# Four weight roundings from ScalarE to VectorE, and three low parts one step later on GpSimd

**Trace summary.** The page is one execution under the profiler, slowest core; times in us unless marked ns, Lnnn a source line. Parts: engine busy times, 40 slices in busy tenths (PEclk is TensorE's granted clock), DMA queues, the critical chain, the costliest instruction groups (busy, mean ns, idle before and its releaser), DMA issues.

```text
span 573.0 us, 8610 instructions
## 1 busy us (share of the span) xinstructions
PE 557.3 (97%) x2908; PEld 500.6 (87%) x2908; DVE 468.9 (82%) x758; ACT 352.6 (62%) x606; POOL 275.8 (48%) x273
## 2 busy tenths in 40 slices
PE   7999899999999999999999999989999999999997
PEld 5677789889998999999999999879999998999997
DVE  5899998878875133898988999889999779999881
ACT  6999998999995455654644454536454445544440
POOL 6789998799965655552000003857666520000000
PEclk9999999999999999999999999999999999999999
DMA  6466665445423233335644332031113225536251
GB/s 171 103 157 142 149 158 127 125 137 139 97 65 93 85 112 110 111 110 173 207 136 161 124 99 67 1 110 56 57 55 97 69 84 191 159 119 220 84 170 51
DMA packets 34172, 67.07 MB, mean 117 GB/s; under 512 B 6864, under 2 KB 18768, under 8 KB 34128
## 3 DMA queue, kind: packets, MB, share of 16 engines
q1 hardware_dynamic: 33984, 66.28, 40.4%
q10 hardware_dynamic: 144, 0.23, 0.1%
HBM read 63.70 MB, written 2.80 MB: 116 GB/s over the span
## 4 chain that ended last, share of the span: by engine, by line
PE 82%; DVE 10%; ACT 4%; issue 3%; DMA 1%; DVEq 0%; ACTq 0%
PE mlp_ps L1130 8%; PE mlp_ps L1132 8%; PE mlp_ps L1131 8%; PE o_ps L1130 6%; PE o_ps L1132 6%; PE o_ps L1131 6%; PE probs_t L1104 4%; PE scores L1130 4%; PE scores L1132 4%; PE scores L1131 4%; PE probs_t L1131 4%; PE probs_t L1132 4%; PE probs_t L1130 4%; PE scores L1089 3%; PE scores L1090 3%
## 5 line engine op out<-in xcount | busy, mean ns | idle before, releaser
L560 POOL TENSOR_TENSOR w_lo<-w_raw,w_hi 128x768 fp32r<-128x768 f32 (+1 forms) x62 | 104.3, 1682 | 62.1 <-ACT w_hi L622 61.7
L560 POOL TENSOR_TENSOR w_lo<-s_sum,w_hi 128x384 fp32r<-128x384 f32 x32 | 38.8, 1229 | 114.5 <-ACT w_hi L622 114.5
L622 ACT ACTIVATE w_hi<-s_sum 128x768 fp32r<-128x768 f32 (+1 forms) x64 | 43.4, 684 | 76.7 <-DVE s_sum L881 51.8
L622 ACT ACTIVATE w_hi<-w_raw 128x768 fp32r<-128x768 f32 (+1 forms) x77 | 56.5, 737 | 31.1 <-PE o_ps L1132 15.7
L602 ACT ACTIVATE soft<-soft,neg_max 112x448 f32<-112x448 f32 x96 | 63.8, 677 | 0.5 <-DVE soft L759 0.5
L759 DVE TENSOR_SCALAR_CACHE_REDUCE soft<-soft,neg_abs 112x448 f32<-112x448 f32 x96 | 60.8, 670 | 2.5 <-ACT soft L592 2.2
L1130 PE MATMUL mlp_ps<-x_hi,w_hi 128*128 128x448 f32 x132 | 49.1, 372 | 0.0
L766 DVE TENSOR_TENSOR p_lo<-probs_t,p_hi 112x896 fp32r<-112x896 f32 x37 | 40.3, 1090 | 10.7 <-ACT p_hi L611 10.6
L1132 PE MATMUL mlp_ps<-x_hi,w_lo 128*128 128x448 f32 x132 | 48.2, 366 | 0.0
L1131 PE MATMUL mlp_ps<-x_lo,w_hi 128*128 128x448 f32 x132 | 48.2, 365 | 0.0
L592 ACT ACTIVATE soft<-scores 112x896 f32<-112x896 f32 x47 | 43.7, 930 | 6.1 <-PE scores L1090 6.1
(11 more groups left out here) (238 smaller groups left out, 1749.7 us busy)
## 6 DMA issues: line engine op xcount, KB each, us to landing
w_raw<-w_units SPq DMA_DIRECT2D x120, 384.0 KB, 3.2
q_raw<-qT SPq DMA_DIRECT2D x24, 224.0 KB, 2.8
k_raw<-kT SPq DMA_DIRECT2D x23, 224.0 KB, 2.8
v_raw<-v_rows SPq DMA_DIRECT2D x24, 112.0 KB, 3.8
inv_all<-inv_rows SPq DMA_DIRECT2D x24, 112.0 KB, 3.1
y_t<-y_out SPq DMA_DIRECT2D x12, 224.0 KB, 2.8
inv_rows<-row_inv SPq DMA_DIRECT2D x24, 1.8 KB, 2.6
k_raw<-kT ACTq DMA_DIRECT2D x1, 224.0 KB, 3.4
```

Source lines behind the costliest of these rows:

```text
L560: pool.tensor_tensor(w_part(w_lo, n), w_source(n), f32(w_part(w_hi, n)), ALU.subtract).then_inc(w_lo_pool, 1)
L622: nc.scalar.activation(w_part(w_hi, n), w_source(n), ACT.Copy).then_inc(w_hi_done, 1)
```

**Old kernel.**

| what | value |
|---|---|
| time of the profiled execution | 574.8 us, span 573.0 us |
| busy, share of the span | TensorE 97%, VectorE 82%, ScalarE 62%, GpSimd 48% |
| busy in 54 to 66 us (of 12.00) | TensorE 10.82, VectorE 10.90, ScalarE 11.22, GpSimd 11.78 |
| busy in 66 to 74 us (of 8.00) | TensorE 7.23, VectorE 7.90, ScalarE 8.00, GpSimd 7.83 |
| busy in 84 to 90 us (of 6.00) | TensorE 6.00, VectorE 5.20, ScalarE 4.82, GpSimd 5.77 |
| busy in 104 to 108 us (of 4.00) | TensorE 4.00, VectorE 3.31, ScalarE 3.93, GpSimd 1.69 |
| busy in 108 to 112 us (of 4.00) | TensorE 2.92, VectorE 3.71, ScalarE 3.97, GpSimd 2.74 |
| busy in 112 to 116 us (of 4.00) | TensorE 3.90, VectorE 3.46, ScalarE 4.00, GpSimd 4.00 |
| busy in 124 to 128 us (of 4.00) | TensorE 3.60, VectorE 2.71, ScalarE 3.97, GpSimd 3.63 |
| one rounding of a 128x768 weight on ScalarE | 0.83 us |

**Task.**

```python
# attention, 2 batches x 12 heads x 448 rows x 64
scores = cap * np.tanh(scale * np.matmul(q, k.transpose(0, 1, 3, 2)) / cap)
attn = np.exp(scores - np.max(scores, axis=-1, keepdims=True))
attn = attn / (np.sum(attn, axis=-1, keepdims=True) + 1e-09)
x = np.matmul(attn, v)            # as 896 tokens x 768
# first layer, 768 -> 2048 -> 768
h = x @ w_in
x = np.where(h > 0.0, h, np.exp(np.minimum(h, 0.0)) - 1.0) @ w_out
# second layer, 768 -> 2048 -> 768
h = x @ w_in2
return np.maximum(0.01 * h, h) @ w_out2
```

**Patch.** Weights 3 to 6 are rounded by VectorE, behind its low part of the probabilities in the same step in which ScalarE rounded them, with the wait for the weight's place. GpSimd's low parts of weights 0 to 2 come at the end of steps 13, 17 and 21. The accumulator column that VectorE's rounding writes gets four more places.

```diff
@@ -149,7 +149,8 @@
 
 
 RAW_ROWS, ITEM_RAWS, LAST_READER = raw_tables()
-HI_ON_DVE = list(range(AHEAD))
+
+HI_ON_DVE = list(range(AHEAD + 4))
 LO_ON_DVE = [n for l in range(2) for n in range(GEMM2[l] + PRE, GEMM2[l] + FULL2)]
 LO_ON_POOL = [n for n in range(ITEMS) if n not in LO_ON_DVE]
 
@@ -180,7 +181,7 @@
         cap_col, cap_neg, cap_abs = sb("cap_col", [P, 1]), sb("cap_neg", [P, 1]), sb("cap_abs", [P, 1])
         neg_abs, cap_inv, s_scale = sb("neg_abs", [P, 1]), sb("cap_inv", [P, 1]), sb("s_scale", [P, 1])
 
-        unread = sb("unread", [P, 2 + AHEAD])
+        unread = sb("unread", [P, 2 + len(HI_ON_DVE)])
         neg_max = sb("neg_max", [QT, 2, 2])
         row_sum, row_den, row_inv = sb("row_sum", [QT, 2, NQ]), sb("row_den", [QT, 2, NQ]), sb("row_inv", [QT, 2, NQ])
         ident = sb("ident", [QT, QT])
@@ -576,8 +577,8 @@
                         x_parts(m)
                 if s % 2 == 0 and s // 2 + 2 < NHEAD:
                     split_qk(s // 2 + 2)
-                if s in (12, 16, 20):
-                    split_w((s - 12) // 4)
+                if s in (13, 17, 21):
+                    split_w((s - 13) // 4)
             for n in LO_ON_POOL[units_ending_at(STEPS - 1)[0] + AHEAD:]:
                 split_w(n)
 
@@ -706,7 +707,8 @@
                 if 2 <= s <= SLOTS + 1:
                     p_high(s - 2)
                 for u in units_ending_at(s - 1):
-                    w_high(u + AHEAD)
+                    if u + AHEAD not in HI_ON_DVE:
+                        w_high(u + AHEAD)
             for u in range(units_ending_at(STEPS - 1)[0], FIRST_UNITS):
                 unit(u)
                 if u - MAT_UNITS in (6, 8, 10):
@@ -806,6 +808,8 @@
 
             def w_high(n):
                 dve.wait_ge(*loaded(n))
+                if place_user(n) is not None:
+                    dve.wait_ge(*done(place_user(n)))
                 nc.vector.tensor_scalar(w_part(w_hi, n), w_source(n), 1.0, 0.0, ALU.mult, ALU.add, accum_out=unread[:, 2 + n:3 + n]
                                         ).then_inc(w_hi_dve, 1)
 
@@ -988,6 +992,9 @@
                     hidden(u)
                 if 2 <= s <= SLOTS + 1:
                     p_low(s - 2)
+                for u in units_ending_at(s - 1):
+                    if u + AHEAD in HI_ON_DVE:
+                        w_high(u + AHEAD)
                 if s % 2 == 1 and 0 <= (s - 3) // 2 < NHEAD:
                     invert((s - 3) // 2)
                 if s in (11, 15, 19):
```

**Effect.** About level: a run takes 0.24% less time than it did.

The changed kernel takes 573.25 us (median of 20 runs, 571.89 to 574.77); the kernel before, in its own 20 runs, 574.55 us (573.02 to 575.97). The ratio is 0.9976, with a 95% interval from 0.9968 to 0.9985: 1.3 us faster (0.9 to 1.8 us by the interval). The profiled execution of the changed kernel took 573.4 us, with a span of 571.6 us. One more run of it, at a granted clock of 0.657, took 784.22 us and stands in no ratio.

What follows compares the result with a forecast made beforehand. Early, gapless ScalarE was taken to pace TensorE; late, VectorE's low part of the probabilities to hold its transposes. The sum was 575.2 - 1.1 (early) + 0.6 (late), so 574.7 us, range 573.4 to 575.9.

Steps and rivals of the forecast that it cites:

- within 0.2%: The middle outcome for the whole kernel's time, neither faster nor slower by over 0.2%, given a chance of 0.56.
- the start of the sum: The time of the kernel before from which the forecast counted, 575.2 us.
- the two parts of the sum: Early, low parts one step later, -1.1 us; late, steps 32 to 37, four roundings on VectorE, +0.6 us.
- the early term: Steps 14 and 18: low parts of weights behind v_both remove TensorE's stops, -1.1 us at the end.
- the delay of weight 3: GpSimd's low parts of weights 3 to 6 come about 1.2 us later, still ahead of their products.
- Both stops go: Steps 14 and 18: value weights ready 1.83 us sooner, so TensorE's stops of 1.21 and 1.18 us vanish.
- Not all of it reaches the end: Early steps: ScalarE lost only its waits for late transposes, 0.33 and 0.78 us, so the gain is 1.1 us.
- and TensorE with it: Step 33: VectorE's low part of the probabilities ends about 0.7 us later, delaying TensorE's next transposes too.
- In step 36 ScalarE starts 0.7 us sooner: Step 36: ScalarE starts 0.7 us sooner and a 0.4 us TensorE gap takes up some of the delay.
- Late part in sum: Steps 32 to 37: moving four roundings from ScalarE to VectorE costs +0.6 us, from +0.3 to +1.2.
- is then full again through step 37: After step 36, VectorE has no idle time through step 37.
- The rival on the slower side: VectorE's four roundings each delay transposes by 0.85 us, its full queue eats the early gain: 576.5 us; slower had 0.14.

**Why the prediction was right in its main reason, and wrong in steps behind it and in size.**

The forecast was 574.7 us, 0.5 us under the 575.18 us of the three runs then known, and gave "within 0.2%" the most chance. Measured are 573.25 against 574.55 us in 20 runs each, 0.24% faster (0.15% to 0.32%), and 573.25 us lies 0.15 us below the stated range of 573.4 to 575.9. Of the 1.45 us between forecast and result, 0.65 us (575.2 - 574.55) are the start of the sum, a median of only three runs. The other 0.8 us are the change, -0.5 us forecast against -1.3 us measured: 0.4 us of them are the two parts of the sum judged below (0.26 us early, 0.15 us late), and 0.4 us lie between the 0.91 us that the traces show from step 14 to 40 and the 1.3 us of the medians, without a known cause. What put the time below the range is thus the start of the sum, the early term and this remainder; the step that failed, the delay of weight 3, pushed the other way. The main cause of the gain: GpSimd's low part of a weight stood ahead of the value weights that TensorE needed next, and stopped it for 1.21 us in step 14 and 1.18 us in step 18. With only the low parts one step later the kernel took 573.32 us, against 574.2 us for the kernel before in runs beside it, and the stretch from TensorE's transposes of step 14 to those of step 40 shortened from 94.31 us by 1.37 us; with only the four roundings on VectorE it took 574.82 us, and the stretch grew by 0.34 us.

- **"Both stops go".** Right in the main: the first went altogether, the second shrank to 0.33 us with the whole change.
- **"Not all of it reaches the end": only ScalarE's idle time of 0.33 us and 0.78 us counts, -1.1 us.** This term was mis-sized: the traces show -1.36 us. The reason was right, since 2.39 us of stops brought 1.36 us; the size was off. The idle time in the row counts from the end of the last row, but ScalarE's rows overlap: with the low parts later p_hi of step 18 starts 0.09 us behind the start of the accumulator read ahead of it, whose row is 0.23 us long. The loss is the distance from start to start: from 59.99 to 63.80 us is 3.81 us before, from 59.23 to 62.12 us is 2.89 us after, so 0.92 us and not 0.78 us; moving that one low part alone brought 0.95 us. For step 14 it is 51.26 - 47.88 = 3.38 us against 50.48 - 47.58 = 2.90 us, 0.48 us and not 0.33 us. The Trainium skill, page "Perfetto Trace Analysis", section "DVE / Act Engine Instruction (TENSOR_ADD, Activation, etc)", says that a reported end is when the write is acknowledged, while the next instruction may begin its prefetch at the end of execution; the overlapping rows agree with that.
- **The low parts of weights 3 to 6 come about 1.2 us later on GpSimd, still "ahead of their products", at no cost.** This is the step that failed. It had the delay about right (1.2 us) and took the reader to be further off than it was: VectorE rounds weight 3 only behind its low part of the probabilities, GpSimd's low part of the weight came 1.3 us later, its product was due 0.23 us behind the old end (111.10 and 111.33 us in the kernel before), and TensorE waited 0.93 us for it in step 33.
- **In step 33 VectorE's queue makes the low part of the probabilities about 0.7 us later, "and TensorE with it".** The queue has its price, but not the one that ended last. Counted from the transposes of step 33, VectorE's hidden row came 0.72 us later (3.37 against 2.65 us) and its low part of the probabilities 0.45 us later (3.91 against 3.46 us), and TensorE waited for neither of them. With the products that need weight 3 moved behind the value products, the wait for it was gone and 0.46 us of delay remained, with a recorded wait of 0.40 us for the bank that VectorE reads late. In the changed kernel it lies under the wait for GpSimd. Together steps 32 and 33 cost 0.94 us where 0.7 were counted.
- **In step 36 ScalarE starts 0.7 us sooner, and a TensorE gap of 0.4 us takes up some of the delay.** The reason agrees with the traces, though weight 5 was not moved alone: without its rounding ahead of it ScalarE's p_hi of step 36 started 0.73 us sooner behind the transposes of that step. The size was not: steps 34 to 37 gave back 0.58 us. Here too the idle time in the row is less than the loss, since from start to start the gap was 0.76 us (126.71 to 127.47) where 0.20 us is usual. Late part in sum: +0.94 - 0.58 + 0.09 = +0.45 us, against +0.6 forecast. Cost and give-back were both counted too small, and the errors partly cancelled; those of the two parts of the change pointed the same way, -0.26 us early and -0.15 us late, and the sum was -0.91 us instead of -0.5 us.
- **VectorE "is then full again through step 37".** It was not: from 117.73 to 130.62 us, steps 35 to 37, the changed kernel's VectorE was busy 11.71 of 12.89 us, and TensorE had no gap there. In the kernel before it was busy 2.71 of 4.00 us in 124 to 128 us.
- **The rival on the slower side**, each rounding delaying the transposes by 0.85 us up to 576.5 us, did not happen (and its own terms do not give 576.5 us: four times 0.85 us on 575.2 us are 578.6 us): with weight 3 rounded by ScalarE again and the other three by VectorE, no delay was left in steps 32 and 33 (8.11 us from the transposes of step 32 to those of step 34, against 8.13 before the change and 9.07 with all four on VectorE), and the kernel took 572.27 us against 574.98 us for the kernel before in runs beside it. Only the rounding in step 32 falls ahead of work that TensorE wants at once.

Not settled is the distance between the 0.91 us of the transposes and the 1.3 us of the medians. The interval holds both, and no wait behind step 40 was found that the change could have moved. Behind step 40 alone eight profiled executions differ by 2.8 us (431.1 to 433.9 us), in no order of the changes.

**What to carry to other kernels.**

When an engine with a strict order works for several readers, ask of every item behind which other it stands and when that one's reader needs it: a product wanted in the next step goes ahead of one wanted ten steps later. When a piece of a chain is given to another engine, follow the chain to its end: the rounding holds VectorE for only 0.86 us, but the next link, GpSimd's low part, started 1.3 us later, and its reader had 0.23 us to spare (before the change the low part ended at 111.10 us, and TensorE took it up at 111.33 us). And price a delay by the distance between two starts of the engine that paces the stretch, against the same distance in an undisturbed step, not by the idle time in a row: rows of 0.33, 0.78 and 0.40 us stood for losses of 0.48, 0.92 and 0.56 us.

**What the runs showed of the hardware that was not expected.**

- A stop of TensorE is paid in part only, even when ScalarE and VectorE are full: 1.21 us cost 0.43 us and 1.18 us cost 0.95 us, because the first time the transposes behind the stop still began 0.49 us before the moment at which ScalarE would have started its next p_hi (50.29 against 47.88 + 2.90), and only 0.05 us before it the second time (62.83 against 59.99 + 2.89). From the start of the transposes to that of p_hi it takes 0.97 us (50.29 to 51.26, 62.83 to 63.80), which leaves losses of 0.48 and 0.92 us.
- TensorE's times between the same transposes repeat within 0.1 us over the profiled executions of kernels that do not differ there (60.24, 60.22, 60.18 us from step 14 to 32; 8.13, 8.11, 8.12, 8.11, 8.12 us from step 32 to 34; 12.88 to 12.98 us from step 37 to 40), while the whole time spreads over about 3 us. A part of a change worth 0.5 us can be read from single executions in this way, where twelve timed runs left it open.
- A rounding of a 128x768 weight on VectorE, with its accumulator, holds the queue for 0.86 us (107.83 to 108.69), on ScalarE for 0.73 us (from the start at 108.35 to the next at 109.08), though the rows say 0.94 and 0.83 us.
